# Attention and two feed-forward layers in one kernel: phi in natural layout, exp kept in PSUM, activation led by one more tile

**Profiler page.** How to read it: one execution, slowest core, us unless ns; L and a number is a source line. 1 busy time by engine, 2 the same in 40 slices (tenths; PEclk the granted TensorE clock), 3 DMA queues, 4 the chain that set the end, 5 groups by cost and what they waited for, 6 DMA issues and landing times.

```text
span 1132.8 us, 14376 instructions
## 1 busy us (share of the span) xinstructions
PE 1033.2 (91%) x5312; PEld 820.8 (72%) x5312; DVE 642.8 (57%) x1152; ACT 428.2 (38%) x900; POOL 262.5 (23%) x204
## 2 busy tenths in 40 slices
PE   4767898899999999999988889899999999999998
PEld 3545666667677778887866666688888888888897
DVE  6889877788877740125566566543444443444343
ACT  4564455555555544434444545322221111111121
POOL 6455566543344304200011111112000000000000
PEclk8988999999999999999999999999999999999999
DMA  4323444333443116432343333211010010010010
GB/s 150 118 85 116 137 132 147 121 109 118 141 135 118 54 51 201 163 107 74 99 126 112 118 105 103 65 34 42 0 38 1 0 38 1 0 38 0 1 38 19
DMA packets 46820, 92.17 MB, mean 81 GB/s; under 512 B 5280, under 2 KB 11424, under 8 KB 46752
## 3 DMA queue, kind: packets, MB, share of 16 engines
q1 hardware_dynamic: 46752, 91.26, 25.0%
HBM read 67.65 MB, written 23.59 MB: 81 GB/s over the span
## 4 chain that ended last, share of the span: by engine, by line
PE 60%; DVE 22%; issue 10%; ACT 6%; POOL 2%; DMA 1%; SPq 0%; ACTq 0%; POOLq 0%; DVEq 0%
PE psum L986 17%; PE psum L967 17%; PE psum L167 12%; DVE h_in L869 5%; DVE prob L579 5%; PE psum L964 5%; ACT g_hi L875 3%; DVE low L567 3%; DVE norm L563 2%; DVE phi L558 2%; PE psum L698 2%; PE psum L657 2%; DVE part L857 2%; PE psum L647 1%; PE psum L667 1%
## 5 line engine op out<-in xcount | busy, mean ns | idle before, releaser
L880 DVE TENSOR_TENSOR g_lo<-h_in,g_hi 128x512 fp32r<-128x512 f32 (+1 forms) x160 | 102.4, 640 | 220.4 <-ACT g_hi L875 220.4
L875 ACT ACTIVATE g_hi<-h_in 128x512 fp32r<-128x512 f32 (+1 forms) x160 | 93.0, 581 | 301.6 <-PE psum L967 266.8
L964 PE MATMUL psum<-g_hi,wb_hi 128*128 128x512 f32 (+1 forms) x320 | 123.9, 387 | 27.9 <-DVE g_lo L880 26.7
L425 ACT ACTIVATE prob<-psum,low 128x128 f32<-128x128 f32 (+1 forms) x144 | 79.7, 553 | 155.5 <-DVE low L567 155.1
L579 DVE TENSOR_SCALAR prob<-prob,total_inv,rest 128x128 f32<-128x128 f32 (+1 forms) x144 | 131.4, 913 | 5.2
L167 PE MATMUL psum<-x_hi,wa_hi 128*128 128x512 f32 (+1 forms) x320 | 124.4, 389 | 4.5 <-ACT stage L139 3.8
L167 PE MATMUL psum<-x_lo,wa_hi 128*128 128x512 f32 (+1 forms) x320 | 126.9, 396 | 0.0
L167 PE MATMUL psum<-x_hi,wa_lo 128*128 128x512 f32 (+1 forms) x320 | 121.6, 380 | 0.0
L964 PE MATMUL psum<-g_hi,wb_lo 128*128 128x512 f32 (+1 forms) x320 | 118.3, 370 | 0.0
L964 PE MATMUL psum<-g_lo,wb_hi 128*128 128x512 f32 (+1 forms) x320 | 118.0, 369 | 0.0
L986 PE MATMUL psum<-x_hi,wa_lo 128*128 128x512 f32 (+1 forms) x320 | 117.7, 368 | 0.0
(11 more groups left out here) (98 smaller groups left out, 1909.6 us busy)
## 6 DMA issues: line engine op xcount, KB each, us to landing
spill<-stage SPq DMA_DIRECT2D x64, 256.0 KB, 3.8
h_in<-spill SPq DMA_DIRECT2D x64, 256.0 KB, 2.6
q_raw<-in_qT SPq DMA_DIRECT2D x15, 640.0 KB, 3.9
k_raw<-in_kT SPq DMA_DIRECT2D x15, 576.0 KB, 4.2
w_stage<-in_w_out SPq DMA_DIRECT2D x32, 256.0 KB, 2.7
v_nat<-in_v_nat SPq DMA_DIRECT2D x16, 320.0 KB, 5.1
q_pair<-in_q_pair SPq DMA_DIRECT2D x16, 288.0 KB, 4.6
w_in_stage<-in_w_in SPq DMA_DIRECT2D x16, 256.0 KB, 4.4
```

The costliest lines, as they stand in the source:

```text
L425: act.activation(prob_tile(i), score(i), ACT.Exp, bias=low[:, i:i + 1], accum_out=total[:, i:i + 1]).then_inc(s_exp, 1)
L875: act.activation(g_hi[:, n % G_RING, 0:t], h_in[:, n % H_RING, 0:t], ACT.Copy).then_inc(s_ghi, 1)
L880: dve.tensor_tensor(g_lo[:, n % G_RING, 0:t], h_in[:, n % H_RING, 0:t], g_hi[:, n % G_RING, 0:t].bitcast(F32), ALU.subtract).then_inc(s_gl ...
L964: mm = pe.matmul(psum[:, 4 * (k % 2) + m, 0:t], w[:, f, cols], g, start=f == 0 and i == 0, stop=f == FT - 1 and i == 2)
```

**Old kernel.**

- time, median of 3: 1135.99 us (1133.64 to 1138.15)
- profiled execution, its time: 1134.55 us
- its span in the profile: 1132.8 us
- TensorE busy: 1033.2 us, 91%
- VectorE busy: 642.8 us, 57%
- ScalarE busy: 428.2 us, 38%
- GpSimd busy: 262.5 us, 23%
- chain that ended last: TensorE 60%, VectorE 22%, issue 10%, ScalarE 6%, GpSimd 2%, DMA 1%
- mean granted clock of TensorE: 0.986 of full speed

**Reference program.**

```python
a = softmax(causal(q @ k.T / sqrt(64)))            # 16 pairs of heads, 576 x 576
q_p = where(q > 0, q, exp(q) - 1) + 1              # phi
mem = (q_p @ M_prev) / ((q_p * z_prev).sum(-1) + 1e-6)
g = 1 / (1 + exp(-beta))
x = g * mem + (1 - g) * (a @ v)                    # 2304 x 512
h = x @ w_in;  u = where(h >= 1, h, where(h <= -1, 0, (h + 1)**2 / 4));  x = u @ w_out
h = x @ w2_in; out = (max(h, 0) + alpha * min(h, 0)) @ w2_out
```

**Patch.** q is loaded in natural layout (tokens on partitions), and phi is made in it for each pair: GpSimd takes the negative part and multiplies phi by a row of z, VectorE sums over the 64 columns of a head, inverts 10 columns and multiplies by the gate, GpSimd multiplies phi by that, and TensorE transposes it in five blocks. GpSimd no longer rounds k; ScalarE does. ScalarE writes exp over the scores in PSUM, and VectorE's scaling reads it there and writes SBUF; the score banks are freed by the scaling. `PAIRS_IN_PLACE = PAIRS`, so this holds for all pairs. In the second projection ScalarE squares tile n+2 after rounding tile n, and VectorE clips and compares one tile further ahead. Declarations of semaphores and call sites that only rename are left out below.

```diff
-            q_pair = sb("q_pair", [P, S])
-            expneg = sb("expneg", [P, S])
-            phi = [sb(f"phi{i}", [P, S]) for i in range(2)]
-            norm = sb("norm", [P, S])
+            q_nat = sb("q_nat", [P, KT, 2, D])
+            expneg = sb("expneg", [P, KT, 2, D])
+            phi = sb("phi", [P, KT, 2, D])
+            phi_z = expneg
+            phiT = [sb(f"phiT{i}", [P, S]) for i in range(2)]
+            z_row = sb("z_row", [P, 2, D])
             v_nat = [sb(f"v_nat{i}", [P, KT, 2, D]) for i in range(2)]
-            mz = [sb(f"mz{i}", [P, 2, P]) for i in range(2)]
+            m_diag = [sb(f"m_diag{i}", [P, P]) for i in range(2)]
...
+            def in_place(p):
+                return p < PAIRS_IN_PLACE
+
+            def exp_tile(p, i):
+                return score(i) if in_place(p) else prob_tile(i)
...
-                def load_q_pair(p):
+                def load_q_nat(p):
                     after(sp, s_phi, p)
-                    sp.dma_start(q_pair[:], qp_in[p]).then_inc(s_qp, 16)
+                    sp.dma_start(q_nat[:], q_nat_in[p]).then_inc(s_qn, 16)
+
+                def load_z(p):
+                    after(sp, s_phiz, p)
+                    sp.dma_start(z_row[:].rearrange("p a d -> p (a d)"), z_in_[p].partition_broadcast(P))\
+                      .then_inc(s_z, 16)
 
                 def load_vm(p):
                     after(sp, s_av, 2 * (p - 1))
-                    sp.dma_start(mz[p % 2][:], mz_in[p]).then_inc(s_vm[p % 2], 16)
+                    sp.dma_start(m_diag[p % 2][:], m_in_[p]).then_inc(s_vm[p % 2], 16)
...
+                    if live(p + 2):
+                        load_z(p + 2)
...
                 def negatives(p):
-                    pool.wait_ge(s_qp, 16 * (p + 1))
-                    after(pool, s_phi, p)
-                    pool.tensor_scalar(expneg[:], q_pair[:], 0.0, -3.4e38, ALU.min, ALU.max).then_inc(s_neg, 1)
-
-                def gate_m(p):
-                    pool.wait_ge(s_vm[p % 2], 32 * (p // 2 + 1))
-                    pool.wait_ge(s_gate, 8)
-                    pool.wait_ge(s_qlo, p + 2)
-                    pool.tensor_scalar(mz[p % 2][:, 0], mz[p % 2][:, 0], gate2[:, p % HP:p % HP + 1], 1.0,
-                                       ALU.mult, ALU.mult).then_inc(s_mgate, 1)
-
-                def times_recip(p):
-                    pool.wait_ge(s_recip, p + 1)
-                    pool.tensor_tensor(phi[p % 2][:], phi[p % 2][:], norm[:], ALU.mult).then_inc(s_phin, 1)
-
-                def split_k(p):
-                    pool.wait_ge(s_k, 16 * p)
+                    pool.wait_ge(s_qn, 16 * (p + 1))
+                    after(pool, s_norm, 4 * p)
+                    pool.tensor_scalar(expneg[:], q_nat[:], 0.0, -3.4e38, ALU.min, ALU.max).then_inc(s_neg, 1)
+
+                def times_z(p):
+                    pool.wait_ge(s_z, 16 * (p + 1))
+                    pool.wait_ge(s_phi, p + 1)
+                    if p > 0:
+                        pool.wait_ge(s_qlo, p + 2)
+                    pool.tensor_tensor(phi_z[:], phi[:], z_row[:].unsqueeze(1).to_broadcast([P, KT, 2, D]),
+                                       ALU.mult).then_inc(s_phiz, 1)
+
+                def times_norm(p):
+                    pool.wait_ge(s_norm, 4 * (p + 1))
+                    pool.tensor_tensor(phi[:], phi[:], norm_gate[:, 0:2 * KT].rearrange("p (t a) -> p t a", a=2)
+                                       .unsqueeze(3).to_broadcast([P, KT, 2, D]), ALU.mult).then_inc(s_phin, 1)
+
+                def scale_k(p):
+                    pool.wait_ge(s_khi, p + 2)
                     pool.tensor_scalar(k_raw[:], k_raw[:], 1.0 / D ** 0.5, 1.0, ALU.mult, ALU.mult).then_inc(s_ks, 1)
+
+                def rest_of_k(p):
                     pool.wait_ge(s_ks, p)
                     after(pool, s_score, NT * (p - 1))
-                    pool.tensor_copy(k_hi[p % 2][:], k_raw[:]).then_inc(s_khi, 1)
-                    pool.wait_ge(s_khi, p + 2)
                     pool.tensor_tensor(k_lo[p % 2][:], k_raw[:], k_hi[p % 2][:].bitcast(F32), ALU.subtract)\
...
-                    pool.wait_ge(s_phin, p)
+                    pool.wait_ge(s_klo, p + 2)
...
-                        gate_m(p + 1)
+                        times_z(p + 1)
                     if live(p + 2):
-                        negatives(p + 2)
-                        split_k(p + 2)
+                        scale_k(p + 2)
                     for f in range(first, (first + last) // 2):
                         split_w(f)
                     if live(p + 1):
-                        times_recip(p + 1)
+                        times_norm(p + 1)
+                    if live(p + 2):
+                        negatives(p + 2)
+                        rest_of_k(p + 2)
...
+                def round_k(p):
+                    act.wait_ge(s_k, 16 * p)
+                    after(act, s_score, NT * (p - 1))
+                    act.activation(k_hi[p % 2][:], k_raw[:], ACT.Copy, scale=1.0 / D ** 0.5).then_inc(s_khi, 1)
+
                 def exps(p, i):
                     act.wait_ge(s_low, NT * p + i + 1)
-                    if i == 0 and p > 0:
-                        act.wait_ge(s_turn, USE[2, p - 1] + 1)
-                    if i == 6 and p > 0:
-                        act.wait_ge(s_turn, USE["tail", p] + 1)
-                    act.activation(prob_tile(i), score(i), ACT.Exp, bias=low[:, i:i + 1],
+                    if not in_place(p):
+                        if i == 0 and p > 0:
+                            act.wait_ge(s_turn, USE[2, p - 1] + 1)
+                        if i == 6 and p > 0:
+                            act.wait_ge(s_turn, USE["tail", p] + 1)
+                    act.activation(exp_tile(p, i), score(i), ACT.Exp, bias=low[:, i:i + 1],
...
-                        ins = act.activation(norm[:, MAIN:S], turn(use)[:, P:P + TAIL], ACT.Identity,
-                                             bias=eps_col[:, 0:1])
+                        ins = act.activation(phiT[(p + 1) % 2][:, MAIN:S], turn(use)[:, P:P + TAIL], ACT.Copy)
                     ins.then_inc(s_turn_sb, 1)
 
-                def norm_out(p):
+                def phi_out(p):
                     use = USE["phi", p]
                     act.wait_ge(s_turn, use + 1)
-                    after(act, s_phin, p)
-                    act.activation(norm[:, 0:MAIN], turn(use), ACT.Identity, bias=eps_col[:, 0:1])\
-                       .then_inc(s_turn_sb, 1)
+                    act.activation(phiT[p % 2][:, 0:MAIN], turn(use), ACT.Copy).then_inc(s_turn_sb, 1)
...
+                    if two_ahead:
+                        round_k(p + 2)
...
                 def make_phi(p):
                     dve.wait_ge(s_expneg, p + 1)
-                    after(dve, s_av, 2 * (p - 1))
-                    dve.scalar_tensor_tensor(phi[p % 2][:], q_pair[:], 0.0, expneg[:], ALU.max, ALU.add)\
-                       .then_inc(s_phi, 1)
-
-                def invert_norm(p):
-                    dve.wait_ge(s_turn_sb, USE["tail", p] + 1)
-                    dve.reciprocal(norm[:], norm[:]).then_inc(s_recip, 1)
+                    if p > 0:
+                        dve.wait_ge(s_turn, USE["tail", p - 1] + 1)
+                    dve.scalar_tensor_tensor(phi[:].rearrange("p t a d -> p (t a d)"),
+                                             q_nat[:].rearrange("p t a d -> p (t a d)"), 0.0,
+                                             expneg[:].rearrange("p t a d -> p (t a d)"),
+                                             ALU.max, ALU.add).then_inc(s_phi, 1)
+
+                def make_norm(p):
+
+                    t = slice(0, 2 * KT)
+                    hp = p % HP
+                    dve.wait_ge(s_phiz, p + 1)
+                    dve.tensor_reduce(norm[:, t], phi_z[:].rearrange("p t a d -> p (t a) d"), AX.X,
+                                      ALU.add).then_inc(s_norm, 1)
+                    dve.wait_ge(s_norm, 4 * p + 1)
+                    dve.tensor_scalar(norm_eps[:, t], norm[:, t], 1e-6, None, ALU.add).then_inc(s_norm, 1)
+                    dve.wait_ge(s_norm, 4 * p + 2)
+                    dve.reciprocal(norm_inv[:, t], norm_eps[:, t]).then_inc(s_norm, 1)
+                    dve.wait_ge(s_norm, 4 * p + 3)
+                    dve.tensor_tensor(norm_gate[:, t].rearrange("p (t a) -> p t a", a=2),
+                                      norm_inv[:, t].rearrange("p (t a) -> p t a", a=2),
+                                      gate[:, 2 * hp:2 * hp + 2].unsqueeze(1).to_broadcast([P, KT, 2]),
+                                      ALU.mult).then_inc(s_norm, 1)
...
+                    if in_place(p):
+                        if i == 0 and p > 0:
+                            dve.wait_ge(s_turn, USE[2, p - 1] + 1)
+                        if i == 6 and p > 0:
+                            dve.wait_ge(s_turn, USE["tail", p] + 1)
+                    dve.tensor_scalar(prob_tile(i), exp_tile(p, i), total_inv[:, i:i + 1], column,
...
```

(96 more changed lines are left out.)

**After the run.** The kernel now needs 3.5% less time.

The kernel takes 1096.83 us (median of 4 runs, 1095.83 to 1098.97) against 1137.07 us of the kernel before in the same measurement: a ratio of 0.9648, with a 95% interval of 0.9613 to 0.9684. The forecast was 1075 us, 1056 to 1100. So 40 of the 61 us forecast came, and they came from other places than the forecast had them.

A forecast was written before the change was run, and what follows sets the result against it. Bound by stretch: VectorE busiest in the first pairs, TensorE nearly bounding from 260 to 413 us, TensorE partly idle in the second projection. Gains of 16, 12, 11 and 22 us, together 61, gave 1075 us, range 1056 to 1100.

The forecast's parts named there:

- I count 22: Second projection: TensorE waited 26.7 us for the activation's low half; one more tile of lead takes rounding out, gaining 22 us.
- the stretch to 234 us, with 11 us of TensorE idle, gives 12: Attention pairs from 120 to 234 us, TensorE busy 102.89 of 114 us: less VectorE work was to gain 12 us.
- The four unfed pairs give 4 us each, 16: First four pairs of heads, without first-projection matmuls, VectorE busier than TensorE: 4 us gained per pair, 16 us together.
- The remaining fed pairs are held by TensorE's own work and give 11: Later pairs with first-projection matmuls, where TensorE nearly bounds (146.26 of 153 us busy): 11 us gained.
- The strongest way to slower: Attention: held score banks and GpSimd's product cost TensorE 4 us in each of 16 pairs, ending near 1178 us; slower 0.05.

**Why the prediction was right and wrong.**

**The direction and the range were right.** Faster was forecast, at 1075 us within 1056 to 1100; 1096.83 us was measured. That the total fell inside was partly luck: a term that was too small made up for part of one with the wrong sign. Below, a stretch of the attention runs from the start of VectorE's first subtraction for x_lo in one pair of heads to that in another, and the second projection from ScalarE's first copy of its results to the last. By the forecast's own terms, the four pairs without first-projection matmuls gave 2.1 us where 16 were forecast, and 3.6 us were lost ahead of them; the next four, to some 234 us, lost 6.7 us where 12 were forecast as a gain; the pairs behind them gave 12.0 where 11 were forecast; the second projection gave 32.2 where 22 were forecast.

**The main cause of the gain is the second projection's longer lead.** The new order of that stage alone, in the kernel before, took 1103.04 us where the kernel before took 1138.02: 35.0 us of the 40 that the whole change brought. Before, as the forecast had it, each tile's compare, clip, square, round and rest ran as one loop over VectorE and ScalarE, of 7.0 us per two tiles. With the square of tile n+2 made after the rounding of tile n, the rounding left the loop: it then waited 21.0 us in all for TensorE to free a buffer, and TensorE's wait for the low half fell from 26.7 to 5.6 us, so TensorE mostly set the pace.

**The step "I count 22" for that stage was mis-sized.** It leaned on the 26.7 us that TensorE's matmul rows show as idle while waiting for the low half of g; over the stage the whole change is worth 32 us, and the new order alone 34. The matmul rows of this starved stage look busier than they are: 0.242 us of busy time for each of them, against 0.226 in the second layer, where TensorE bounds. The windows of the kernel before, of the stage's 512-wide tiles and of a stretch of the second layer with 512-wide matmuls alone (span, PE, PEld, DVE, ACT, POOL, clock, DMA share, GB/s):

```profile
565.00:735.80 170.80, 145.52 (x601) 107.79 (x602) 102.54 (x150) 77.92 (x127) 28.55 (x22) 1.00 0.34 106
```

```profile
800.00:900.00 100.00, 100.00 (x443) 82.81 (x442) 41.54 (x60) 15.35 (x23) 0.00 (x0) 1.00 0.03 11
```

and the same tiles in the kernel after:

```profile
557.00:697.10 140.10, 135.30 (x593) 109.48 (x593) 102.51 (x147) 78.49 (x125) 28.49 (x22) 1.00 0.42 128
```

By matmul time 25 of 170.8 us were free. By weight loads, 107.79 us were loads, and in the second layer loads fill 82.81 of 100 us; at that density the stage needs an estimated 130 us, so some 41 were free. It came to 140.1 us. The Trainium skill says of TensorE ("Perfetto Trace Analysis", section "Identifying the Most-Contended Engine") that the busy share of its matmuls is not a good measure of how close it is to its limit, because matmuls are pipelined, and that the busy share of the weight loads is one to use instead. The traces agree as far as they go: 30.7 us were gained, more than the 25 that the matmul rows left free and less than the 41 by the weight loads; that all 41 can be had is not shown.

**The step "the stretch to 234 us, with 11 us of TensorE idle, gives 12" had the wrong sign.** The loss lies from pair 2 to pair 7, where GpSimd splits the weights of the first projection: 11.5 us. The forecast counted what GpSimd gained and lost, and not where in its program the operations stood. The subtraction that makes k_lo moved behind the scaling of phi; the load of the next k waits for it, and the loads of the second half of the weights wait behind that load in the same queue. GpSimd then waited 27.6 us in seven waits for weights, VectorE 23.8 us for GpSimd's product with z, and TensorE for the score banks; before the change GpSimd had not waited for weights at all. With only those loads moved ahead of the load of k, the kernel took 1069.24 us, 27.6 less than the changed kernel, and GpSimd's waits for weights fell to 1.9 us. (The two 27.6 are equal by chance.) In that kernel it is 119.2 us from pair 2 to pair 7, 14.4 less than before the change: about the gain that the forecast had given to this stretch. So the change as made holds a loss of some 27 us.

**TensorE's clock took a share of that loss.** The changed kernel around one of the stalls, in windows:

```profile
178.00:183.00 5.00, 0.74 (x3) 0.13 (x1) 2.46 (x8) 0.45 (x1) 2.17 (x2) 0.91 0.62 202
183.00:185.00 2.00, 1.23 (x5) 1.17 (x6) 0.99 (x4) 1.43 (x5) 0.00 (x0) 0.50 0.86 199
185.00:189.00 4.00, 4.00 (x17) 1.84 (x16) 1.02 (x2) 1.68 (x4) 1.76 (x2) 0.51 0.78 272
189.00:197.00 8.00, 8.00 (x50) 6.73 (x49) 4.14 (x13) 5.58 (x14) 7.71 (x6) 1.00 0.01 3
```

TensorE had stood for 5.02 us, waiting for VectorE's scaling, and came back at a granted clock of 0.5, the 1.2 GHz level, until 189 us. Twelve matmuls of probabilities with v took 2.83 us at that level, and 1.45 us in a pair at the full 2.4 GHz. From 75 to 220 us the mean was 0.87; with the weights' loads first, from 75 to 217 us, it was 0.98. From pair 2 to pair 7 the traces have the same 657 matmuls, busy for 116.58 us in the changed kernel and for 104.65 with the loads first. So a stall of 5 us cost more than 5; how much of the 27.6 us is the clock's was not separated.

**"The four unfed pairs give 4 us each, 16" was too much.** From pair 0 to 2 it was 2.5 us a pair, and ahead of pair 0 the change lost 3.6. A scaling out of PSUM took 0.640 us and not the 0.514 of a reduction, so 39 us of scaling went and not 57. The gain of these two pairs is that of exp's place: with exp put back into SBUF, and phi's new path kept, they take 45.9 us, where the kernel before takes 45.1 and the changed kernel 40.2. So the work that phi's new path takes from VectorE shortened them by nothing; what holds them in its place was not isolated. The 3.6 us come with phi's new path, since with exp back in SBUF pair 0 is as late (34.54 us, against 35.05 in the changed kernel and 31.41 before); which wait makes them was not isolated. Pairs 2 and 3 carry splits already and belong to the point above.

**"The remaining fed pairs are held by TensorE's own work and give 11" was right in kind.** From pair 7 to 15 the change gained 13.9 us: 23.8 us a pair in place of 25.5, with TensorE busy 152.97 of the 153 us from 260 to 413. With exp put back into SBUF it is 24.3 us a pair, so phi's new path, with the rounding of k on ScalarE, gives about two thirds of that gain.

**The strongest way to slower** had GpSimd's product ahead of VectorE's sums, and the held score banks, make TensorE wait 4 us more in all 16 pairs. VectorE's wait for that product appeared, but only where GpSimd also splits weights, and the held banks added at most about 4 us to it: from pair 2 to pair 7 the changed kernel took 145 us, and 141 with exp put back into SBUF.

**What to carry to other kernels.**

Before reordering an engine's program, list which transfers its operations release, and what stands behind those transfers in the issuing queue: moving one subtraction later delayed a load, and through it two others, for 27.6 us. Size the room in a starved matmul stage by the share of weight loads, set against a stage of the same shapes that TensorE bounds, and take the idle time of the matmul rows for less than the room: here they left 25 us and 30.7 were gained. When one change has several parts, marks at the same instructions in each trace show which part gains and which loses, even where the total looks plausible.

**What the hardware showed that was not expected.**

A scaling of 256 columns from SBUF takes very different times, by what GpSimd does meanwhile. The timeline of the kernel before:

```profile
265.41 2.67 POOL L366 TENSOR_TENSOR k_lo<-k_raw,k_hi 128x1152 fp32r<-128x1152 f32 x1
...
265.80 2.43 DVE L579 TENSOR_SCALAR prob<-prob,total_inv,rest 128x256 f32<-128x256 f32 x1
...
271.89 0.41 DVE L579 TENSOR_SCALAR prob<-prob,total_inv,rest 128x256 f32<-128x256 f32 x1
```

It took 2.43 us during GpSimd's subtraction and ended just behind it; later in the pair it took 0.41. Out of PSUM, in the kernel after, a scaling of that shape took 0.55 us wholly inside the same subtraction:

```profile
162.37 2.67 POOL L390 TENSOR_TENSOR k_lo<-k_raw,k_hi 128x1152 fp32r<-128x1152 f32 x1
...
162.80 0.55 DVE L629 TENSOR_SCALAR prob<-psum,total_inv,rest 128x256 f32<-128x256 f32 x1
```

All 32 scalings of that shape out of PSUM took 0.54 or 0.55 us. With exp put back into SBUF and the rest of the kernel after kept, the four that ran almost wholly beside a two-input operation of GpSimd took 2.35 to 2.70 us, and the eighteen that met none 0.41 to 0.51: in this pair of kernels it is the place of the operand that decides.

By shape, of the kernel before and then after:

```profile
L579 DVE TENSOR_SCALAR prob<-prob,total_inv,rest 128x256 f32<-128x256 f32 x32 | 32.4, 1012 | 1.2
...
L579 DVE TENSOR_SCALAR prob<-prob,total_inv,rest 128x576 f32<-128x576 f32 x16 | 9.3, 579 | 0.6
```

```profile
L629 DVE TENSOR_SCALAR prob<-psum,total_inv,rest 128x256 f32<-128x256 f32 x32 | 17.4, 544 | 1.2
...
L629 DVE TENSOR_SCALAR prob<-psum,total_inv,rest 128x576 f32<-128x576 f32 x16 | 14.0, 877 | 0.6
```

So reading from PSUM is slower by itself, 877 against 579 ns for the 576-wide tile, and faster on the whole: its 32 scalings of 256 columns average 544 ns, and those from SBUF 1,012 ns. The Trainium skill ("VectorE: DVE Perf Modes", section "Why PSUM operands drop a tier") states the first half, that a PSUM operand costs an fp32 operation its doubled rate. The traces agree in direction, and the second half decided here.
